# Layer 2's weight combinations formed during layer 1's attention, through two staging places

### What is the reference?

```python
# q, k, v: (4, 8, 576, 64); x: 2304 tokens x 512; w_in 512 x 2048; w_out 2048 x 512; all float32
rel = pos[:, None] - pos[None, :]
mask = (rel >= 0) & (rel < 64)
scores = np.where(mask, q @ k.T / 8, -1e9)
attn = softmax(scores)                  # + 1e-9 in the denominator
x = (attn @ v), heads beside each other # 2304 x 512
h = x @ w_in;   x = np.maximum(0.01 * h, h) @ w_out      # layer 1
h = x @ w_in2;  out = (h * np.cos(h)) @ w_out2           # layer 2
```

### What was edited?

The mixed products of layer 2 are now formed in the attention pairs of chunks 2 to 4. A matrix pair is spread over three attention pairs (`MIX_PARTS`: two, two and three products). In an attention pair ScalarE makes the high halves ahead of the exponentials; GpSimd makes the sums and the low halves ahead of that pair's `move_blocks`, behind the move of the pair before. Each product goes to one of two staging places of 256 KB and from there to DRAM; the place is used again once its store has landed. The first group of tokens loads the mixed weights from DRAM, as the other two do. To make room, layer 1's ring of hidden tiles has three places instead of four. Between the products of layer 2 the down projections go in groups of three, with the products two by two (`GAPS`), and VectorE's `add_u2` comes ahead of one `times_cosine`.

```diff
-GR = 4
+GR = 3
-GAPS = (2, 1, 2, 1, 2, 1, 3)
+GAPS = (0, 3, 0, 3, 0, 3, 3)
+MIX_SLOTS = 3
+MIX_PARTS = ((P1, P6), (P2, P7), (P5, P4, P3))
+def mix_part(c, p):
+    w = PAIRS * (c - 2) + p
+    return (w // MIX_SLOTS, w % MIX_SLOTS) if c >= 2 else None
...
# SyncE
+            def load_pair(i):
+                if i == 0:
+                    sp.wait_ge(w_ready, 2 * FT)
+                else:
+                    sp.wait_ge(mixed_done, PRODUCTS * i)
+                for k in range(2):
+                    sp.dma_start(w_raw[:, k, :], w_in[FT + 2 * i + k]).then_inc(w_raw_in[k], 16)
+            def store_mixed(i, e):
+                u = mix_number(i, e)
+                sp.wait_ge(mixed_done, u + 1)
+                sp.dma_start(mixed_dram[i, :, e], stage[u % 2][:].bitcast(F32)).then_inc(mixed_stored[u % 2], 16)
...
# GpSimd
             for c in range(2, N1):
-                for p in range(PAIRS - 1):
-                    move_blocks(c, p)
+                for p in range(PAIRS):
+                    i, part = mix_part(c, p)
+                    if blocks_before(c, p):
+                        pool.wait_ge(moved, blocks_before(c, p))
+                    if part == 0:
+                        sum_w(i)
+                    for e in MIX_PARTS[part]:
+                        split_mixed(i, e)
+                    if p < PAIRS - 1:
+                        pool.wait_ge(mixed_done, mix_number(i, MIX_PARTS[part][-1]) + 1)
+                        move_blocks(c, p)
...
# ScalarE, in attention(c, k)
                 if r == 4 and p < PAIRS:
                     exps(c, p)
+                if r == 2 and p < PAIRS and c >= 2:
+                    i, part = mix_part(c, p)
+                    for e in MIX_PARTS[part]:
+                        mixed_hi(i, e)
...
             def mixed_hi(i, e):
+                u = mix_number(i, e)
+                if e == P1:
                     act.wait_ge(w2_sums_done, 3 * i + 3)
                 if e == P3:
                     act.wait_ge(w2_last_sum_done, i + 1)
+                if u >= 2:
+                    act.wait_ge(mixed_stored[u % 2], 16 * (u // 2))
+                act.activation(stage[u % 2][:, 0], w_products[e], ACT.Copy).then_inc(mixed_hi_done, 1)
...
# ScalarE, in window(q)
                 copy_p1(q)
-                if q == 0:
-                    for e in range(P6):
-                        mixed_hi(1, e)
...
-                if c == 0 and 1 <= i < FP - 1:
-                    for e in range(PRODUCTS):
-                        mixed_hi(i + 1, e)
...
# VectorE, in window(q)
                     times_cosine(q - 1, 1)
-                    times_cosine(q - 1, 0)
                 add_u2(q)
                 if q >= 1:
+                    times_cosine(q - 1, 0)
                     g2_lo(q - 1, 1)
```

### Where does the old version spend its time?

The page is one execution under the profiler, slowest core; times in us unless marked ns, Lnnn a source line. Parts: engine busy times, 40 slices in busy tenths (PEclk is TensorE's granted clock), DMA queues, the critical chain, the costliest instruction groups (busy, mean ns, idle before and its releaser), DMA issues. The chain is left out here.

```text
span 869.2 us, 13242 instructions
## 1 busy us (share of the span) xinstructions
PE 845.5 (97%) x5022; PEld 718.0 (83%) x5022; DVE 489.1 (56%) x747; ACT 376.0 (43%) x817; POOL 309.7 (36%) x511
## 2 busy tenths in 40 slices
PE   7899999999999999999999989999999999999998
PEld 5788877887777877888887878888888988899896
DVE  5666655436563565533322578676666566765654
ACT  4676433334333333333534555455433354443433
POOL 2665154403542055405845577756030005000000
PEclk9999999999999999999999999999999999999999
DMA  6567111202112111023213475344462332532401
GB/s 222 178 202 232 40 52 53 71 32 89 53 52 77 63 50 41 2 73 109 73 49 126 156 265 180 109 179 161 163 235 85 111 144 85 198 128 86 170 1 72
DMA packets 32318, 97.12 MB, mean 112 GB/s; under 512 B 2944, under 2 KB 5888, under 8 KB 29184
## 3 DMA queue, kind: packets, MB, share of 16 engines
q1 hardware_dynamic: 32256, 96.28, 32.0%
HBM read 72.16 MB, written 24.12 MB: 111 GB/s over the span
## 5 line engine op out<-in xcount | busy, mean ns | idle before, releaser
L691 PE MATMUL h_ps<-xc,mixed 128*128 128x384 f32 x1008 | 205.0, 338 | 8.7 <-DVE h L1169 4.4
L642 PE MATMUL y_ps<-g_both,w_down 128*128 128x512 f32 (+1 forms) x960 | 213.0, 370 | 0.1
L691 PEld LDWEIGHTS h_ps<-xc,mixed 128*128 128x128 f32 x1008 | 180.2, 188 | 28.0 <-issue 10.0
L642 PEld LDWEIGHTS y_ps<-g_both,w_down 128*128 128x128 f32 x960 | 167.2, 188 | 32.1 <-issue 3.0
L625 PE MATMUL h_ps<-x_hi,w_up 128*128 128x512 f32 (+1 forms) x640 | 185.5, 374 | 0.0
L434 POOL COPY probsT<-probs 32x128 f32<-32x128 f32 x336 | 106.0, 315 | 177.7 <-DVE probs L1066 94.2
L712 PE MATMUL y_ps<-w_down,g 128*128 128x512 f32 x576 | 155.9, 394 | 0.3 <-DVE g L1211 0.3
L625 PEld LDWEIGHTS h_ps<-x_hi,w_up 128*128 128x128 f32 x640 | 114.5, 189 | 22.1 <-issue 2.8
L1131 DVE TENSOR_TENSOR g_raw<-h_ps,act_in 128x512 f32<-128x512 f32 (+1 forms) x80 | 50.9, 636 | 144.4 <-ACT act_in L836 144.4
L625 PE MATMUL h_ps<-x_lo,w_up 128*128 128x512 f32 (+1 forms) x320 | 118.0, 369 | 0.0
L712 PEld LDWEIGHTS y_ps<-w_down,g 128*128 128x128 f32 x576 | 106.2, 188 | 13.7 <-DVE g L1211 0.8
(11 more groups left out here) (93 smaller groups left out, 828.0 us busy)
## 6 DMA issues: line engine op xcount, KB each, us to landing
mixed<-mixed_w SPq DMA_DIRECT2D x16, 1792.0 KB, 7.6
mixed_w<-mixed SPq DMA_DIRECT2D x8, 1792.0 KB, 7.0
qk_sb<-qk SPq DMA_DIRECT2D x36, 288.0 KB, 3.8
v_sb<-values SPq DMA_DIRECT2D x36, 256.0 KB, 3.1
w_raw<-w_in SPq DMA_DIRECT2D x32, 256.0 KB, 4.3
w_raw<-w_out SPq DMA_DIRECT2D x32, 256.0 KB, 2.9
x<-layer_out SPq DMA_DIRECT2D x3, 1536.0 KB, 11.7
layer_out<-y_out SPq DMA_DIRECT2D x4, 1024.0 KB, 5.2
```

The source lines that it names most:

```text
L642: mm = pe.matmul(y_ps[m // 2][:, m % 2, 0:width], w_down[:, j, w, cols], g_both[:, r, g, 0:width], start=j == 0 and a == 0, stop=j == FT - ...
L691: mm = pe.matmul(h_ps[:, e % 2, 0:HALF], mixed[q % 2][:, e, w, kt], xc[:, e, x, kt], start=e in OPENS and kt == 0 and a == 0, stop=kt == K ...
```

### How fast was the old version?

| what | value |
|---|---|
| median of 3 runs | 872.57 us (871.43 to 876.38) |
| profiled execution: own time, span | 871.02 us, 869.2 us |
| TensorE busy | 845.5 us (97%) |
| VectorE, ScalarE, GpSimd busy | 56%, 43%, 36% |
| TensorE busy, 155 to 470 us (attention beside layer 1, then the last chunk) | 315.0 of 315 us |
| TensorE busy, 470 to 540 us (start of layer 2) | 63.5 of 70 us |
| granted clock from 50 us on | 1.00 |
| exponentials on ScalarE, 4 to a pair (L811) | 391 ns each |
| one pair in the trace: exponentials from 306.65 us, block transpose of VectorE ends | 310.30 us |
| the next pair: exponentials from 315.65 us, block transpose ends | 321.66 us |
| ScalarE copy of one mixed product (L909) | 404 to 409 ns |
| transfer of 256 KB, issue to landing (w_raw<-w_out) | 2.9 us |
| transfer of 1792 KB (mixed<-mixed_w) | 7.6 us |

### What happened to the run time?

Run time went up by 7.3%.

The changed kernel takes 936.53 us (median of 4, 934.81 to 936.89) against 872.70 us of the kernel before in the same session: a ratio of 1.0727, 95% interval 1.0705 to 1.0749. It is 64 us slower; the forecast was 903 us with an upper bound of 928.

A forecast was written before the change was run, and what follows sets the result against it. TensorE, busy 97% of the span, was taken to bound the kernel. From 872.6 us, 7 us of gain was subtracted and 37 us of attention-pair delay added, giving 903 us, range 870 to 928.

The forecast's parts named there:

- Direction and mechanism: Attention pairs of three chunks: two of three pairs take 13 to 15 us between moves, overrunning 9.3 us; slower, chance 0.77.
- the sums: GpSimd's three weight sums of a matrix pair, behind the last move and waited for by ScalarE: 3.1 us.
- a store: Store of a staging place to DRAM, which the third product of a three-product part needs: about 3 us.
- the part between: The attention pair between the two overrunning ones in each three; claimed to win back 1.5 us.
- The gain in layer 2: TensorE's waits for VectorE and ScalarE in layer 2, 8.5 us, mostly at its start; 7 us credited.
- the order: New order of layer 2's products: same work between each product and the one needing its bank, so no gain.
- The start of each chunk: Starts of the chunks whose attention pairs do the mixing; the prediction gave them no term of their own.
- The cut of the chain: Loss in three chunks' attention pairs, 14 to 20 us each, some 45; counted as 37, every step being taken at its latest.
- The strongest way to the other side: Attention pairs: slack and lead absorb ScalarE's waits, only the gain stays, 865 us; faster by over 0.5% had chance 0.18.
- the slack of the moves: Time between the end of GpSimd's move and the next release in attention pairs: about 3 us, deducted once.
- the lead of two tiles: Lead that, in the opposing case, would absorb ScalarE's waits together with the moves' slack; no separate size given.
- the held-up leaky copies: Leaky copies, said to be held up by the same blocking of ScalarE as the attention pairs; no separate size given.

The follow-up runs named there:

- the fastest kernel: Changed kernel with mask first, three staging places, exponentials ahead of copies, new shares of products among pairs and layer 2's old order: 865.11 us, ratio 0.991 against the kernel before.

### Why was the prediction wrong?

The kernel became slower because attention pairs beside layer 1 ran late: ScalarE, GpSimd and SyncE had the mixing in their orders ahead of work that TensorE waits for. Layer 2 started 71.1 us later and then gave back 7.3. Of the 71.1 us, 48.6 lie in the rounds from one of GpSimd's moves to the next (220.1 us for the 18 rounds of chunks 2 to 4, where the kernel before took 171.5), 20.3 at the starts of these chunks, and 2.2 behind the last move. With the mask loaded first, three staging places and the exponentials ahead of the copies, and nothing else changed, the kernel took 870.6 us instead of 936.5.

**Direction and mechanism: right.** The prediction said that two of three pairs would need 13 to 15 us from one move of GpSimd to the next, as sums or a store stand between them, and that TensorE has a pair ready every 9.3 us. The trace has 13.7 us in the mean for a pair with the sums and 13.9 us for one with three products, against 9.6 us in the kernel before. Single terms were off and made up for each other: the sums took 2.3 us and not 3.1, a store 2.0 us and not 3, and the part between, 9.1 us in the mean, won back 0.5 us and not 1.5. Each link was taken away: without the sums, and with them ScalarE's wait for GpSimd, the kernel took 900.8 us; with a third place 899.3 us; with the exponentials first, and the mask, 890.9 us against 915.5 with the mask alone.

**The gain in layer 2: right.** It was credited with 7 us and measured 7.3. It comes from the mixing being gone: the kernel before with the new order of products alone took 872.4 us against 872.2, and the kernel with the three repairs and the products shared out anew among the pairs took 865.1 us with the old order, no more than with the new one (866.6). The prediction had said that the order earns nothing.

**The size: wrong, and two steps failed.** The forecast was 30 us of loss, and the loss was 64.

- *The start of each chunk, at which the sum put nothing.* It costs 20.3 us. The chunk's mask came in SyncE's order after the stores of the first pair's products, and VectorE waited 9.4 us for it in one chunk, 19.9 us in three. I had read what the new stores in the DMA queue's order need, and not what stands behind them. With that load moved ahead, and nothing else, the kernel took 915.5 us, 21.0 less; its rounds stayed at 220.0 us, and outside them only 1.9 us of the delay were left.
- *The cut of the chain.* The prediction's terms gave 14 to 20 us in each of three chunks, 42 to 60 in all; it took "some 45" and then 37, as each step had been taken at its latest. Measured were 15.8, 16.1 and 16.6 us, 48.6 in all. The chain was right and the cut had no ground: these are waits of in-order engines for each other. With the chain uncut and the measured gain, 872.7 - 7.3 + 48.6 is 914.0, within 2 us of the kernel with the mask moved.

Together they explain 31.9 of the 34 us by which the sum for the time ahead of layer 2 was off (71.1 against 37). The 2.2 us behind the last move have no experiment.

**The clock was left out too, but is not a third term of the sum.** I took the granted clock, 1.00 from 50 us on in the kernel before, as given. With TensorE idle for some us at a time it fell again and again, and of the 71.1 us TensorE spent 49.4 idle and 21.7 on the same matmuls at a lower clock. With 294 useless matmuls in the waits the mean clock rose from 0.976 to 0.985, so that the idleness does cause it; but the kernel became only 5.1 us faster, and the rounds didn't become shorter (220.0 us). Where other engines set the time, a slow TensorE takes its loss out of its own waits.

The strongest way to the other side, that the slack of the moves and the lead of two tiles would absorb ScalarE's waits and end at 865 us, gives by chance the time of the repaired kernel (865.1 us), in which those links are taken out. As written, the lead did absorb most of the held-up leaky copies (the copies of layer 1's hidden tiles; 4.7 us of waits), and the moves' 3 us of slack absorbed nothing like a delay of 4 to 6 us a pair.

What the parts cost can't be added: the third place and the sums left out brought 37.3 and 35.7 us alone, and 55.7 together, as the rounds can hardly become shorter than TensorE's own work makes them (169.7 us with both, 171.5 in the kernel before). How the 48.6 us divide among the links is therefore not a question with one answer. The smaller ring of hidden tiles was not tried by itself; in the fastest kernel, which has it too, layer 2 starts 1.8 us later than in the kernel before (472.3 against 470.5 us), so it can hardly be a large part of the loss.

### What carries over to other kernels?

Work that is moved off a bound engine's path into idle time of others is moved into their orders, and the price is read there: for each new instruction or DMA issue with a wait, list what stands behind it on the same engine, and who waits for that. Compare the whole loop, from one release back to the same release, with the time the bound engine takes for a round; where the loop is longer, the excess is paid in every round, and don't shave the sum without a reason. Look at the first round by itself: its inputs may stand behind something that the later rounds don't wait for. Links taken out of such a loop bring gains that don't add up, as nothing more is won once the loop fits. And when TensorE's clock falls in the waits of such a loop, don't add that to the loop's length: here the same rounds took 220 us with the clock at either mean.

### What did the runs show of the hardware?

TensorE's clock fell after waits in a stream of dense work. Four stretches of 4 us around two such waits in the changed kernel (length, busy time and records of TensorE, of its loads, VectorE, ScalarE, GpSimd; granted clock, DMA share, GB/s):

```profile
186.00:190.00 4.00, 0.76 (x17) 0.70 (x18) 2.40 (x6) 1.66 (x6) 3.58 (x10) 1.00 0.00 0
190.00:194.00 4.00, 4.00 (x14) 3.10 (x14) 0.40 (x1) 0.00 (x0) 1.73 (x3) 0.57 0.50 165
...
224.00:228.00 4.00, 0.64 (x17) 0.50 (x17) 1.38 (x2) 0.00 (x0) 0.00 (x0) 0.99 0.80 269
228.00:232.00 4.00, 4.00 (x14) 3.19 (x12) 1.13 (x2) 3.23 (x11) 0.00 (x0) 0.58 0.01 4
```

In the first and third TensorE is nearly idle at a clock of 0.99 to 1.00; in the one behind it is busy throughout, at 0.57 and 0.58, so mostly at the lower of its two levels (1.2 of 2.4 GHz). The low clock comes after the wait and not in it. It doesn't come after every wait: from 172 to 180 us of the same trace TensorE was busy for 4.27 of 8 us, with the clock at 1.00. The Trainium skill, "TensorE: Matmul & The Clock Gate", Part 1, says that the array's clock is at half rate when it has been idle and is released by activity; the trace agrees. Over the whole kernel, with waits for the move in 18 pairs, the same matmuls took 21.7 us more of TensorE's time, 2.3% of 933.0 us.

A DMA issue that waits for a semaphore holds up all that SyncE would issue behind it: the mask was issued at 222.61 us, right behind three stores from 217.82 us on and two loads, and with the mask ahead of the stores the kernel was 21.0 us faster. The Trainium skill, "DMA: Bandwidth & Descriptors", Anatomy of one DMA, says that such a wait takes place on the issuing sequencer ahead of dispatch, which is what the trace shows.

GpSimd's sums of 128x256 took 0.73 to 0.79 us each in the mean beside layer 1, where they had taken 0.97 to 1.08 us at the start of layer 2 in the kernel before. No run shows why.
